# Dense stage of a fused attention, dense and routed kernel: split float32r products replaced by plain float32 products

## What was changed

The dense stage multiplies `wi`, `x_cols`, `g` and `wo` as plain float32, one `mm` call where there were three. The splits of the weights, of x_cols and of g are gone, and ScalarE writes g itself. The weights are loaded into three buffers instead of one raw buffer. The loops over quarters are unrolled. The routing tables move from x_cols' place to the place of the x_cols parts; `w2_raw` moves to x_cols' place, and the ring of fetched rows has 6 places instead of 8.

```diff
-RX = 8
+RX = 6
-X_AT = {(0, 2): (1, (0, 1)), (0, 3): (1, (2, 3)), (1, 1): (2, (0, 1)), (1, 2): (2, (2, 3))}
-FIRST_X_TILES = {3: 0, 5: 1, 7: 2, 9: 3}
+WEIGHT_BUFFERS = NQ - 1
@@ program
-        wi_hi = sb("wi_hi", [P, KT, FQ], F32R)
-        wi_lo = sb("wi_lo", [P, KT, FQ], F32R)
-        wo_hi = sb("wo_hi", [P, FT, DM], F32R)
-        wo_lo = sb("wo_lo", [P, FT, DM], F32R)
-        wi_raw = sb("wi_raw", [P, KT, FQ], F32)
-        wo_raw = sb("wo_raw", [P, FT, DM], F32)
+        wi, wo = [], []
+        for n in range(WEIGHT_BUFFERS):
+            wi.append(sb(f"wi{n}", [P, KT, FQ], F32))
+            wo.append(sb(f"wo{n}", [P, FT, DM], F32))
...
@@ SyncE
+                if q >= WEIGHT_BUFFERS:
+                    sp.wait_ge(h_done, (q - WEIGHT_BUFFERS + 1) * (STEPS * FT))
+                sp.dma_start(wi[n][:, :, :], w_in.rearrange("(k p) (q f) -> q p k f", p=P, q=NQ)[
+                    q, :, :, :]).then_inc(wi_in[q], 16)
...
@@ ScalarE
-                nc.scalar.activation(xt_hi[c][:, k, :], x_cols[:, k, 512 * c:512 * c + 512],
-                                     ACT.Copy).then_inc(xt_hi_done, 1)
...
-                        nc.scalar.activation(gp[f % 2][:, :], sq[f % 2][:, :], ACT.Identity,
-                                             scale=sb_sb[:, 0:1], bias=sb_sb[:, 1:2]).then_inc(gp_done, 1)
+                        nc.scalar.activation(g[:, f, :], sq[f % 2][:, :], ACT.Identity,
+                                             scale=sb_sb[:, 0:1], bias=sb_sb[:, 1:2]).then_inc(g_done, 1)
@@ VectorE
-                        nc.vector.tensor_copy(g_hi[:, f, :], gp[f % 2][:, :]).then_inc(g_hi_done, 1)
-                        v_.wait_ge(g_hi_done, m + 1)
-                        nc.vector.tensor_tensor(g_lo[:, f, :], gp[f % 2][:, :], g_hi[:, f, :].bitcast(F32),
-                                                ALU.subtract).then_inc(g_lo_done, 1)
@@ TensorE
-                            mm(ps[:, f, :], wi_hi[:, k, cols], xt_hi[c][:, k, :], start=(k == 0), stop=False)
-                            mm(ps[:, f, :], wi_hi[:, k, cols], xt_lo[c][:, k, :], start=False, stop=False)
-                            last_mm = mm(ps[:, f, :], wi_lo[:, k, cols], xt_hi[c][:, k, :], start=False,
-                                         stop=(k == KT - 1))
+                            last_mm = mm(ps[:, f, :], wi[n][:, k, cols], x_cols[:, k, 512 * c:512 * c + 512],
+                                         start=(k == 0), stop=(k == KT - 1))
...
-                            mm(ps[:, 4 + t, :], g_hi[:, f, tile], wo_hi[:, f, :], start=(f == 0), stop=False)
-                            mm(ps[:, 4 + t, :], g_hi[:, f, tile], wo_lo[:, f, :], start=False, stop=False)
-                            last_mm = mm(ps[:, 4 + t, :], g_lo[:, f, tile], wo_hi[:, f, :], start=False,
+                            last_mm = mm(ps[:, 4 + t, :], g[:, f, tile], wo[n][:, f, :], start=(f == 0),
                                          stop=(f == FT - 1))
```

More of the change, by code:

```diff
@@ L211, in program @@
         place[0] = after_raw
[L212 to L218, removed]
+        place[0] = after_route = after_raw + 4 * KT * TOK
+        place[0] += 2 * 4 * KT * DE
+        after_w1 = place[0]
+        g = sb("g", [P, FT, 512], F32)
+        place[0] += 4 * DE
         y_acc = sb("y_acc", [P, TT, DM], F32)
@@ L222, in program @@
         sq = [sb(f"sq{c}", [P, 512], F32) for c in range(2)]
-        gp = [sb(f"gp{c}", [P, 512], F32) for c in range(2)]
+        place[0] += 2 * 4 * 512
         yT = [sb(f"yT{c}", [P, DM], F32) for c in range(4)]
@@ L226, in program @@
         assert place[0] <= base + 207 * 1024, place[0] - base
-        place[0] = after_x - 4 * KT * TOK
+        place[0] = after_raw
         midf = sb("midf", [P, TT], F32)
@@ L308, in program @@
         exp_all = sb("exp_all", [1, NSL], F32)
-        assert place[0] <= after_x, (place[0], after_x)
+        assert place[0] <= after_route, (place[0], after_route)
         place[0] = after_x
@@ L313, in program @@
         w1_raw = sb("w1_raw", [P, KT, DE], F32)
-        place[0] = after_raw
+        place[0] = after_x - 4 * KT * TOK
+        w2_raw = sb("w2_raw", [P, KE, DM], F32)
+        place[0] = after_route
         w1_hi = sb("w1_hi", [P, KT, DE], F32R)
         w1_lo = sb("w1_lo", [P, KT, DE], F32R)
-        w2_raw = sb("w2_raw", [P, KE, DM], F32)
-        assert place[0] == after_xt
+        assert place[0] == after_w1
         h_slot = sb("h_slot", [P, DE], F32)
@@ L403, in program @@
         x_done = sem("x_done")
[L404 to L409, removed]
+        wi_in = [sem(f"wi_in{q}") for q in range(NQ)]
+        wo_in = [sem(f"wo_in{q}") for q in range(NQ)]
         y_zero = sem("y_zero")
@@ L413, in program @@
         sq_done = sem("sq_done")
-        gp_done = sem("gp_done")
-        g_hi_done = sem("g_hi_done")
-        g_lo_done = sem("g_lo_done")
+        g_done = sem("g_done")
         y_done = sem("y_done")
@@ L543, in _, with load_quarter @@
             load_v(PAIRS - 1)
[L546 to L550, removed]
+            def load_quarter(q):
+                n = q % WEIGHT_BUFFERS
+                if q == 0:
                     sp.wait_ge(bits_done, MASK_UNITS * GROUPS)
[L553 to L562, removed]
+                if q >= WEIGHT_BUFFERS:
+                    sp.wait_ge(h_done, (q - WEIGHT_BUFFERS + 1) * (STEPS * FT))
+                sp.dma_start(wi[n][:, :, :], w_in.rearrange("(k p) (q f) -> q p k f", p=P, q=NQ)[
+                    q, :, :, :]).then_inc(wi_in[q], 16)
+                if q >= WEIGHT_BUFFERS:
+                    sp.wait_ge(y_done, (q - WEIGHT_BUFFERS + 1) * TT)
+                sp.dma_start(wo[n][:, :, :], w_out.rearrange("(q k p) f -> q p k f", p=P, q=NQ)[
+                    q, :, :, :]).then_inc(wo_in[q], 16)
+            for q in range(NQ):
+                load_quarter(q)
             def store_y(c):
@@ L585, in _ @@
             e0 = sp.value_load(star_i[0:1, 0:1], min_val=0, max_val=NE - 1)
-            sp.wait_ge(wi_split, NQ * 2 * KT)
-            sp.wait_ge(wo_split, NQ * 2 * FT)
+            sp.wait_ge(y_done, WEIGHT_BUFFERS * TT)
             load_w1(e0)
@@ L688, in _ @@
                     place_masks(i, z)
[L690 to L705, removed]
             pool.wait_ge(x_done, (PAIRS - 1) * BACKS + CHUNKS_PER_PAIR)
@@ L710, in _ @@
                 G.memset(y_acc[:, 4 * c:4 * c + 4, :], 0.0).then_inc(y_zero, 1)
-            with pool.Fori(1, NQ) as q:
-                split_weights(q, False)
-                hold()
             def fetch(s, index, n=TOK):
@@ L826, in keep_oT @@
                 nc.scalar.activation(oT[c][:, :], value_bank(c), ACT.Copy).then_inc(oT_done, 1)
-            def round_x_cols(c, k):
-                nc.scalar.activation(xt_hi[c][:, k, :], x_cols[:, k, 512 * c:512 * c + 512],
-                                     ACT.Copy).then_inc(xt_hi_done, 1)
             def pair(i, first, early, prev_early, earlier, last):
@@ L844, in pair @@
                             keep_units(i - 1, TILES_PER_PAIR + t, earlier, prev_early, prev_early and not earlier)
[L845 to L851, removed]
             pair(0, True, True, False, False, False)
@@ L875, in affine @@
                         act.wait_ge(sq_done, m + 1)
-                        act.wait_ge(g_lo_done, q * (STEPS * FT) + max(c * FT + f - 1, 0))
-                        nc.scalar.activation(gp[f % 2][:, :], sq[f % 2][:, :], ACT.Identity,
-                                             scale=sb_sb[:, 0:1], bias=sb_sb[:, 1:2]).then_inc(gp_done, 1)
+                        if f == 0:
+                            act.wait_ge(y_done, q * TT + 4 * c)
+                        nc.scalar.activation(g[:, f, :], sq[f % 2][:, :], ACT.Identity,
+                                             scale=sb_sb[:, 0:1], bias=sb_sb[:, 1:2]).then_inc(g_done, 1)
                     if last and c >= 1:
@@ L897, in quarter @@
                             keep_oT(PAIRS - 1, 1, False)
[L898 to L902, removed]
                     affine(FT - 1)
@@ L1138, in keep_x @@
                                         oT[c][:, P * lo:P * hi], ALU.mult).then_inc(x_done, 1)
[L1140 to L1144, removed]
             def pair(i, first, last_):
@@ L1173, in pair @@
                         widen_inv(i - 1, 1)
-                    if last_ and tt - 1 in FIRST_X_TILES:
-                        rest_x_cols(0, FIRST_X_TILES[tt - 1])
             m, n = half(0, True), half(0, False)
@@ L1301, in square @@
                         v_.wait_ge(relu_done, m + 1)
-                        v_.wait_ge(gp_done, q * (STEPS * FT) + max(c * FT + f - 1, 0))
+                        v_.wait_ge(g_done, q * (STEPS * FT) + max(c * FT + f - 1, 0))
                         nc.vector.tensor_tensor(sq[f % 2][:, :], relu[f % 2][:, :], relu[f % 2][:, :],
                                                 ALU.mult).then_inc(sq_done, 1)
[L1307 to L1312, removed]
```

(36 more changed lines are left out.)

## What the kernel has to compute

```python
def _moe_ref(x, w_in, w_out, s, b):      # x 1536x512, w_in 512x2048, w_out 2048x512
    h = x @ w_in
    r = np.maximum(h, 0.0)
    g = s * (r * r) + b
    return (g @ w_out).astype(np.float32)

def reference(**kwargs):
    attn_out = _attn_ref(**attn_kwargs)   # 2 batches, 8 heads, 768 positions, 64 wide
    x = attn_out.transpose(0, 2, 1, 3).reshape(B * S, H * D)
    x = _moe_ref(x=x, **moe_kwargs)
    return _moe2_ref(x=x, **moe2_kwargs)  # logits, argmax, two products by the chosen expert's weights
```

## Baseline

| | before |
|---|---|
| time, median of 3 runs | 703.56 us (703.09 to 703.97) |
| the profiled execution | 703.51 us, span 701.7 us |
| PE busy | 679.3 us, 97% of the span, 3646 instructions |
| PEld busy | 525.3 us, 75% |
| DVE busy | 370.4 us, 53% |
| ACT busy | 300.3 us, 43% |
| POOL busy | 240.8 us, 34% |
| PE in the chain of work that ended last | 88% |

### One profiled run, no edit

The page is one execution under the profiler, slowest core; times in us unless marked ns, Lnnn a source line. Parts: engine busy times, 40 slices in busy tenths (PEclk is TensorE's granted clock), DMA queues, the critical chain, the costliest instruction groups (busy, mean ns, idle before and its releaser), DMA issues.

```text
span 701.7 us, 10787 instructions
## 1 busy us (share of the span) xinstructions
PE 679.3 (97%) x3646; PEld 525.3 (75%) x3646; DVE 370.4 (53%) x661; ACT 300.3 (43%) x580; POOL 240.8 (34%) x236
## 2 busy tenths in 40 slices
PE   7999999999999999999999999999999999999995
PEld 3667676667767678888888888888885788888884
DVE  5856566567665656567535645544396611333110
ACT  5757577566776732223311233122254322443221
POOL 4887455637560570044007201700001212121111
PEclk9999999999999999999999999999999999999998
DMA  9913124042100430003001100010155531011011
GB/s 264 308 48 113 52 63 114 1 113 69 46 23 12 133 120 0 1 1 120 1 1 60 60 0 0 0 61 1 61 178 166 207 140 60 31 32 46 31 60 50
DMA packets 22224, 49.94 MB, mean 71 GB/s; under 512 B 3288, under 2 KB 5720, under 8 KB 22168
## 3 DMA queue, kind: packets, MB, share of 16 engines
q1 hardware_dynamic: 19184, 41.07, 18.7%
q0 software_dynamic: 2480, 7.87, 3.4%
q10 hardware_dynamic: 504, 0.29, 0.1%
HBM read 42.92 MB, written 6.55 MB: 71 GB/s over the span
## 4 chain that ended last, share of the span: by engine, by line
PE 88%; DVE 4%; ACT 3%; issue 2%; DMA 1%; POOL 0%; ACTq 0%; POOLq 0%; DVEq 0%
PE ps L1646 9%; PE ps L1589 8%; PE ps L1632 7%; PE ps L1749 6%; PE ps L1787 6%; PE ps L1751 6%; PE ps L1789 6%; PE ps L1750 6%; PE ps L1788 6%; PE ps L1847 3%; PE ps L1849 3%; PE ps L1848 3%; PE ps L1882 3%; PE ps L1880 3%; PE ps L1881 3%
## 5 line engine op out<-in xcount | busy, mean ns | idle before, releaser
L1102 DVE TENSOR_REDUCE neg_max<-ps 128x1 f32<-128x768 f32 x96 | 91.0, 948 | 17.1 <-PE ps L1589 17.1
L871 ACT ACTIVATE relu<-ps 128x512 f32<-128x512 f32 x48 | 28.7, 598 | 166.3 <-PE ps L1751 166.3
L805 ACT ACTIVATE probs<-ps,neg_max 128x768 f32<-128x768 f32 x96 | 87.0, 911 | 3.9 <-DVE neg_max L1102 3.9
L1632 PE MATMUL ps<-cst,probs 128*128 128x128 f32 x576 | 84.0, 276 | 2.9 <-DVE pt L1115 1.3
L817 ACT ACTIVATE pt<-ps 128x384 f32<-128x384 f32 x144 | 66.5, 495 | 37.0 <-PE ps L1632 36.1
L1632 PEld LDWEIGHTS ps<-cst,probs 128*128 128x128 f32 x576 | 65.0, 141 | 14.4 <-DVE pt L1115 6.3
L1749 PE MATMUL ps<-xt_hi,wi_hi 128*128 128x512 f32 x192 | 75.7, 394 | 0.0
L1787 PE MATMUL ps<-wo_hi,g_hi 128*128 128x512 f32 x192 | 74.8, 390 | 0.0
L1751 PE MATMUL ps<-xt_hi,wi_lo 128*128 128x512 f32 x192 | 74.8, 389 | 0.0
L1789 PE MATMUL ps<-wo_hi,g_lo 128*128 128x512 f32 x192 | 74.7, 389 | 0.0
L1750 PE MATMUL ps<-xt_lo,wi_hi 128*128 128x512 f32 x192 | 74.7, 389 | 0.0
(11 more groups left out here) (204 smaller groups left out, 1314.7 us busy)
## 6 DMA issues: line engine op xcount, KB each, us to landing
w_raw<-w SPq DMA_DIRECT2D x16, 512.0 KB, 6.5
raw_q<-qT SPq DMA_DIRECT2D x30, 192.0 KB, 4.4
raw_k<-kT SPq DMA_DIRECT2D x29, 192.0 KB, 4.0
wi_raw<-w_in SPq DMA_DIRECT2D x4, 1024.0 KB, 5.1
wo_raw<-w_out SPq DMA_DIRECT2D x4, 1024.0 KB, 5.3
pair_raw<-kT SPq DMA_DIRECT2D x8, 384.0 KB, 7.1
pair_raw<-qT SPq DMA_DIRECT2D x8, 384.0 KB, 6.5
v_sb<-v SPq DMA_DIRECT2D x16, 192.0 KB, 2.5
```

Of the source, the lines that this page charges most:

```text
L805: nc.scalar.activation(probs[s][:, :], score_bank(s), ACT.Exp, bias=neg_max[:, s:s + 1], accum_out=row_sum[:, c, r, 0:1]).then_inc(exp_don ...
L1102: nc.vector.tensor_reduce(neg_max[:, s:s + 1], score_bank(s), AX, ALU.max, negate=True).then_inc(max_done, 1)
L1632: last_mm = nc.tensor.transpose(unit(tt, h, first, i < EARLY, i - 1 < EARLY)[:, P * u:P * u + P], probs[tt % BUFFERS][:, P * kt:P * kt + P ...
```

## A guess before measuring

The prediction took TensorE to bound the dense stage: 703.6 us plus 73 us for 384 longer products, minus 1 us of side effects, gave 775.6, so 776 us, 8 times in 10 between 770 and 782 us.

## On the chip

Slower: a run takes 9.8% more time than it did.

The changed kernel takes 772.47 us (median of 4, 771.08 to 774.47), the kernel before 703.33 us (median of 4, 702.99 to 703.97). The ratio is 1.0984, with a 95% interval of 1.0957 to 1.1012: 69 us slower, where 73 - 1 were forecast, and inside the range of 770 to 782 us.

A forecast was written before the change was run, and what follows sets the result against it.

The forecast's parts named there:

- 73 - 1: Dense stage: 384 products each 0.19 us longer on TensorE add 73 us; side effects take off 1 us.
- TensorE bounds the dense stage: Dense stage: TensorE is busy 80.00 us of each 80, so splits removed from other engines lie off the path.
- a plain product that the kernel already had: First slot of the routed stage, line 1829: its plain float32 product gives 0.87 us, against 0.68 for three float32r matmuls.
- The 1 us that I took off for side effects: Around the dense stage: fewer x_cols roundings and a longer last step hiding routed-stage loads and splits save 1 us.
- The way in which it could have become faster: Dense products at the value product's pace (line 1646) would save 86 us, giving 617 us; chance of faster 0.03.

## Looking back

### Why the prediction was right

**TensorE bounds the dense stage, so the splits removed from the other engines give nothing.** Right, and shown. The change took 79 us of work off VectorE and 68 us off GpSimd and the kernel became 69 us slower (703.33 to 772.47 us, ratio 1.0984, 1.0957 to 1.1012). With the matmuls alone exchanged, and all splits, waits and buffers kept, the kernel took 772.84 us, the same. TensorE is busy for 80.00 us of 80 in the stage in both kernels.

**The main cause is the price of a product on TensorE.** The stage has 384 products of 128x128 by 128x512. As three float32r matmuls each took 0.680 us; as one plain float32 call it takes 0.858 us, in two records of 0.429. 384 x 0.178 = 68.4 us, and the end of the stage moved by 67.9 us. The price is one of columns: it is that of four passes over 512 columns at 2.4 GHz (0.853 us) where the split product has three matmuls. That there are four passes is read from the time and not seen in the trace. When three of every four plain products were cut to half of their columns, a cut product took 0.432 us, half as long. With only the first of the two loops made plain, the kernel took 736.47 us, and its steps alternated between 13.73 us for 16 plain products and 10.90 us for 16 split ones.

**The size was read off a plain product that the kernel already had**, in the first slot of the routed stage. I took 0.87 us, the average of two pieces of the chain: 12 records in 5.24 us (0.873 a product) and 4 in 1.72 us (0.86). The dense products took 0.858. The longer piece was the worse guide, for a reason that the trace shows: its first record starts 0.51 us before its second, and all the others are 0.429 us apart. These are the weight loads of that line in the kernel before:

```profile
537.76 0.30 PEld L1829 LDWEIGHTS ps<-w_raw,hT 128*128 128x128 f32 x2
538.30 0.19 PEld L1829 LDWEIGHTS ps<-w_raw,hT 128*128 128x128 f32 x1 [0.24 <-issue]
538.73 0.19 PEld L1829 LDWEIGHTS ps<-w_raw,hT 128*128 128x128 f32 x1 [0.24 <-issue]
```

The steady step stood in the trace of the kernel before and would have given 0.858. Taking 0.87 cost 384 x 0.012 = 4.6 us: without it the forecast would have been 771 us, where the four executions took 771.08 to 774.47 us. That term is the main part of the distance between 776 us and the measured 772.5. The 1 us that I took off for side effects (fewer roundings of x_cols beside the last heads, a longer last step that hides work of the routed stage) was at most half there: the stage ends 67.9 us later, 0.5 us less than its products give.

**The way in which it could have become faster was rightly held unlikely.** I had put against my sum that plain float32 records of the attention's value product cost only 0.17 us for 384 columns, which would have made the change worth 86 us. That product fills 64 of the array's 128 columns and alternates between two heads. With the same work in another order, one head after the other, its 24 records took 6.69 us in place of 4.09, and the kernel 744.36 us. In both orders the starts of the records fall into two rows with steps of 0.322 us, the price of two passes over 384 columns at 2.4 GHz (0.320 us). So such a record costs what a dense one costs for its columns; two of them ran at once in the two halves of the array, which a product over all 128 columns cannot do.

**What the removed splits are worth where TensorE does not hide them.** With one float32r matmul a product (the two lo terms left out of the sums) and the lo parts still computed, the kernel took 627.5 us, with VectorE 90% busy in the middle of the stage. Without computing the lo parts it took 555.16 us. So the same kind of work that was worth nothing in the change is worth 72 us once the products are cheap. In the stage itself 45 us of that are shorter waits of TensorE, and 23 us are what its higher mean clock gave back (0.93 in place of 0.79). The change bought it with TensorE's time, the one thing that the stage lacks.

**What would beat both kernels.** The one-matmul kernel of 555.16 us does, by 21% against the kernel before, but it drops the two lo terms of every dense product and so computes something less exact. Of the runs that kept all three terms over all columns none was faster than the kernel before, even where the lo terms gave up bits: with the lo terms read as bfloat16 it took 711.37 us (ratio 1.0107), and with these grouped 704.99 us (1.0001, 0.9982 to 1.0020).

**Open.** A float32r matmul of 512 columns costs 0.0133 us more than its columns at 2.4 GHz, a record of a plain product only 0.0025 us. Why was not found. It is neither the pace of the weight loads (with 256 columns a matmul came after 0.12 us, with as many loads) nor the order of the terms (the grouped order took 704.04 us, ratio 1.0008).

### What to carry to other kernels

Before simplifying a split product to plain float32, compare what each form costs TensorE and ask which engine has room: in this kernel three float32r matmuls are 0.680 us of TensorE and one plain float32 call is 0.858 us, and no saving on VectorE or GpSimd comes back as time while TensorE is full. Look for a product of the wanted kind that the kernel already runs and read its distance from one start to the next where the steps are even (0.429 us a record here), not the length of a piece divided by its records, which can hold a longer first step (0.437 us here). And check that it uses the array in the same way: records that run side by side in its two halves looked almost twice as cheap as they are (0.17 us each, at a step of 0.32 us).

### What the runs showed of the hardware

- One plain float32 `mm` call over 512 columns is two records, 0.4291 us apart (32 in 13.73 us). That is 2 x 512 columns at 2.4 GHz (0.4267 us) plus 0.0025 us. The same holds for records of other widths: 0.216 us for 2 x 256 columns (16 products in 8.61 us, 12 of them cut) and 0.3225 us for 2 x 384 columns in the value product. The Trainium skill, "TensorE: Matmul & The Clock Gate", section "Wait — 56ns, not 53.3ns?", gives a fixed 2.5 ns a matmul at that clock: the plain records, each taken as one matmul of 2 x 512 columns, agree with it, the float32r ones (0.2267 us for 0.2133 us of columns) and the bfloat16 ones read with a step of two (0.225 us) do not.
- Alternating float32r and bfloat16 matmuls cost 0.02 us a triple: 0.70 us against 0.68, 7.3 us in the kernel. With the types grouped the loss was gone (704.99 us).
- VectorE's square of 128x512 float32 took 0.69 us in the dense stage whenever no GpSimd instruction ran beside it: 34 of the 48 squares of the kernel before (at most 0.693 us), 31 of 48 in the kernel with one float32r matmul a product and all splits (at most 0.695 us). Every square that took longer, up to 1.78 us, ran beside GpSimd's splitting of weights; ten squares of the kernel before ran beside it and took 0.68 to 0.69 us all the same. The slow squares are thus tied to GpSimd's work in time; no run took that work away alone.
- TensorE's granted clock stayed at 1.00 with plain products back to back, and fell to a mean of 0.80 (350 to 400 us, kernel with one float32r matmul a product and all splits) where it worked in short bursts between waits for VectorE.
